# A fifth, narrower list of expert widths in front of four, in a top-k attention and mixture-of-experts kernel

**Trace summary.** The page is one execution under the profiler, slowest core; times in us unless marked ns, Lnnn a source line. Parts: engine busy times, 40 slices in busy tenths (PEclk is TensorE's granted clock), DMA queues, the critical chain, the costliest instruction groups (busy, mean ns, idle before and its releaser), DMA issues. The chain is left out here.

```text
span 450.5 us, 8693 instructions
## 1 busy us (share of the span) xinstructions
PE 396.5 (88%) x2769; PEld 341.6 (76%) x2769; DVE 286.2 (64%) x1399; ACT 238.4 (53%) x428; POOL 232.8 (52%) x225
## 2 busy tenths in 40 slices
PE   2986779989799799897788999999999999999993
PEld 1553547867587687686677888878899999999792
DVE  2599999999999999999899966501020202122210
ACT  2233468987887888888798883123112122131320
POOL 4045468889889789899899814302011101020310
PEclk9999977999999999999999999999999999999998
DMA  4213142033060240232100108968999776777400
GB/s 104 55 41 66 26 123 55 1 68 108 8 167 2 46 129 0 67 127 94 28 1 2 28 3 276 360 224 259 393 320 327 244 261 207 254 255 242 174 22 21
DMA packets 56354, 58.44 MB, mean 130 GB/s; under 512 B 37102, under 2 KB 37102, under 8 KB 56304
## 3 DMA queue, kind: packets, MB, share of 16 engines
q1 hardware_dynamic: 54128, 53.10, 38.1%
q0 software_dynamic: 2176, 4.73, 2.9%
HBM read 45.99 MB, written 13.92 MB: 133 GB/s over the span
## 5 line engine op out<-in xcount | busy, mean ns | idle before, releaser
L515 POOL TENSOR_TENSOR rest<-below,scores 128x576 f32<-128x576 f32 x69 | 96.2, 1411 | 45.0 <-DVE below L1239 45.0
L705 PE MATMUL ps_o<-v_aug,pT 128*128 128x128 f32 (+2 forms) x800 | 100.9, 275 | 0.7 <-ACT pT L1050 0.7
L705 PEld LDWEIGHTS ps_o<-v_aug,pT 128*128 128x128 f32 (+1 forms) x800 | 93.9, 181 | 2.2 <-issue 1.3
L520 POOL TENSOR_TENSOR probs<-scores,probs 128x576 f32<-128x576 f32 x66 | 93.0, 1426 | 1.0 <-ACT probs L1026 1.0
L1140 ACT ACTIVATE scores<-ps_s 128x288 f32<-128x288 f32 x64 | 26.1, 411 | 104.8 <-PE ps_s L943 102.0
L1174 DVE MAX8 cand<-scores 128x8 f32<-128x96 f32 x432 | 72.4, 241 | 12.1 <-ACT scores L1000 12.0
L676 PE MATMUL ps_t<-ident,probs 128*128 128x128 f32 x360 | 54.7, 284 | 21.1 <-ACT pT L1050 15.2
L676 PEld LDWEIGHTS ps_t<-ident,probs 128*128 128x128 f32 x360 | 39.4, 143 | 36.2 <-issue 19.9
L943 PE MATMUL ps_s<-scores 128*128 128x192 f32 (+3 forms) x448 | 66.5, 306 | 0.0
L943 PEld LDWEIGHTS ps_s<-scores 128*128 128x128 f32 x448 | 64.4, 191 | 1.0 <-issue 0.7
L584 POOL DMA_INDIRECT out_dram<-yo,numbers x15 | 13.8, 919 | 96.7 <-DVE yo L1515 77.8
(11 more groups left out here) (156 smaller groups left out, 399.4 us busy)
## 6 DMA issues: line engine op xcount, KB each, us to landing
w_sb<-in_moe_w_dram SPq DMA_DIRECT2D x9, 2048.0 KB
scores<-in_moe_w_dram SPq DMA_DIRECT2D x7, 2048.0 KB, 13.0
dispatched<-empty SPq DMA_DIRECT2D x18, 257.0 KB, 4.0
scores<-dispatched SPq DMA_DIRECT2D x21, 192.8 KB
out_dram<-empty SPq DMA_DIRECT2D x9, 256.0 KB, 2.6
q_nat<-in_q_dram SPq DMA_DIRECT2D x16, 128.0 KB, 2.4
k_nat<-in_k_dram SPq DMA_DIRECT2D x16, 128.0 KB, 2.4
v_aug<-in_v_dram SPq DMA_DIRECT2D x16, 128.0 KB, 2.4
```

The costliest lines, as they stand in the source:

```text
L515: nc.gpsimd.tensor_tensor(rest[:, n % 3, :], below[:, n % 3, :], score_tile(n), ALU.mult).then_inc(rest_ready, 1)
L520: nc.gpsimd.tensor_tensor(probs[:, n % PROBS, 0:S], score_tile(n), probs[:, n % PROBS, 0:S], ALU.subtract).then_inc(masked_ready, 1)
L705: last = nc.tensor.matmul(dst, lhs, v_aug[:, g % 2, c, h, 0:width], start=(c == 0), stop=(c == TT - 1))
```

**Old kernel.**

| | before |
|---|---|
| time, median of 3 runs | 451.02 us (449.84 to 452.3) |
| span of the profiled execution | 450.5 us |
| TensorE matmul busy | 396.5 us (88%), 2769 instructions |
| VectorE busy | 286.2 us (64%) |
| ScalarE busy | 238.4 us (53%) |
| GpSimd busy | 232.8 us (52%) |
| matmuls of the w1 product, one with 192 columns, 128 to 192 columns in all | L943, 448 of them, 66.5 us |
| matmuls of the w2 product, 156 to 192 columns | L961, 320 of them, 50.5 us |

**Computes.**

```python
# attention: q, k, v are (2, 8, 576, 64) f32
scores = scale * q @ k.T
kth    = 32nd largest of each row
attn   = softmax(where(scores >= kth, scores, -1e9)) @ v
# mixture of experts: x is the attention output as (1152, 512)
logits = x @ w_gate                      # 8 experts
e      = argmax(logits); gate = softmax(logits)[e]
disp[e, pos] = x                         # at most capacity = 288 tokens for an expert
h = relu(disp @ w1[e])                   # w1: (8, 512, 1024)
y = h @ w2[e]                            # w2: (8, 1024, 512)
out[token] = gate * y[e, pos]            # tokens over capacity stay 0
```

**Patch.** One more list is put in front of the four, so there are five copies of the expert code on TensorE. Its first width is 96, and so the code that places the first expert's rows from the attention output directly (`hot`) is now used by the first two lists. The tables of limits that VectorE fills and compares grow from 3 x 8 to 4 x 8 entries.

```diff
-    WIDTHS = [[128, 192, 192, 192, 180, 156, 128, 128],
+    WIDTHS = [[96, 188, 188, 184, 176, 144, 120, 104],
+              [128, 192, 192, 192, 180, 156, 128, 128],
               [192, 256, 216, 192, 180, 156, 144, 132],
               [CAP, CAP, 264, 240, 216, 180, 156, 144],
               [CAP, CAP, CAP, CAP, CAP, CAP, 232, 192]]
-    assert WIDTHS[0][0] == P and all(P < widths[0] for widths in WIDTHS[1:]) and max(WIDTHS[0]) <= CAP and len(FIRST_PARTS) == NSUB and BOOST > 2 * E * (N + 1)
+    LEADS_HOT = 2
+    assert all((widths[0] <= P) == (n < LEADS_HOT) for n, widths in enumerate(WIDTHS)) and max(WIDTHS[0]) <= CAP and len(FIRST_PARTS) == NSUB and BOOST > 2 * E * (N + 1)
@@ def narrowest(n, profiles):
                 if len(profiles) == 1:
-                    experts(profiles[0], n == 0)
+                    experts(profiles[0], n < LEADS_HOT)
                     return
                 with pe.If(misfitting < n + 1):
-                    experts(profiles[0], n == 0)
+                    experts(profiles[0], n < LEADS_HOT)
                 with pe.Else():
                     narrowest(n + 1, profiles[1:])
```

**Effect.** The kernel now needs 0.92% less time.

| | before | after |
|---|---|---|
| time, median of 4 runs | 451.66 us (449.84 to 452.87) | 447.83 us (447.07 to 448.53) |
| ratio to before, 95% interval | | 0.9908 [0.9882, 0.9934] |
| span of the profiled execution | 450.5 us | 446.8 us |
| idle of TensorE before the second expert's w2 product | 0.98 us | 0.1 us |

The kernel is faster by 3.8 us. The interval of the ratio stands for 3.0 to 5.3 us. The forecast was 446.5 us, with a range of 444.8 to 449.0. The 4.5 us less than the 451.02 us of before that it stands for would be within this interval too, so the time alone does not test the sum; the trace does.

A forecast was written before the change was run, and what follows sets the result against it. From 318.8 us TensorE was taken to bound the kernel without a gap, before that the landing of the second expert's w2. Savings of 4.7 us plus about 0.1, less 0.3 of loss, gave 446.5 us, range 444.8 to 449.0.

The forecast's parts named there:

- the sum: Columns times passes removed behind the landing of the second expert's w2: 5,888 at 0.80 ns, 4.7 us.
- One term of the sum: Seventh and last experts' w1 products, 8x64 and 24x64 columns times passes at 0.80 ns: 1.6 us.
- The forecast's share for those places: Second to sixth experts: 4x64, 4x128, 8x128, 4x128 and 12x128 columns times passes removed, at 0.80 ns.
- about 0.1 us for shorter transposes: Transposes of slightly fewer rows were to add about 0.1 us to the gain.
- the 0.80: Price in ns per column and pass on TensorE, from 64 passes: 10.43 us at 192 columns, 7.14 at 128.
- so I expect none: TensorE passes below 128 columns: no floor from loading 128 stationary columns, so they keep getting cheaper.
- 0.3 us of loss: Allowance for the third expert's w2 load starting up to about a microsecond sooner and sharing bandwidth with the awaited transfer.
- a gain of about 3: Case of a floor at 112 ns a pass below 128 columns: the gain shrinks by 1.6 us to about 3.
- The counter-example: Eight passes of 96 columns in 0.66 us, 82 ns each against 112 ns at 128, taken as showing no floor.
- the first expert's 1.6 us: First expert's 32x64 columns times passes, ending before the second expert's w2 lands and only lengthening that wait.

**Why the prediction held and where its sum was wrong.**

The kernel went from 451.66 to 447.83 us (ratio 0.9908, 95% interval 0.9882 to 0.9934). The forecast was 446.5 us, and its range, 444.8 to 449.0, held the time. The direction was right, and so was the place of two thirds of the expected gain. One term of the sum did not exist. A forecast without that term, 448.1 us, lies within the same range, so the range's having held says nothing for the term.

**The main cause.** The gain is the smaller number of token columns in the second to sixth experts (192 to 188, 192 to 188, 192 to 184, 180 to 176 and 156 to 144), which all had more than 128 columns before and still have after. With these five widths alone (the first, seventh and last put back to 128) the kernel took 447.32 us, ratio 0.9907 [0.9872, 0.9942], which is the whole gain. Between the start of the second expert's w2 product and the end of the last product TensorE works without a gap. That stretch took 124.40 us with the old widths in five lists, and 121.18 us with the five wide places changed: 3.22 us. The forecast's share for those places was (256 + 512 + 1024 + 512 + 1536) x 0.80 ns = 3.07 us, and about 0.1 us for shorter transposes. That is right through two small misses: a column above 128 costs 0.83 ns (10.43 us at 192 columns, 7.87 at 144), because the row at 128 that the 0.80 was drawn through lies on the floor, and the transposes of the chain became only about 0.03 us shorter.

**The step that failed: "so I expect none" for a floor below 128 columns.** The forecast took 0.80 ns per column below 128 too and counted 8 x 64 and 24 x 64 for the last two experts, 1.6 us. Their w1 products measured 7.13 us at 120 columns and 7.12 us at 104, against 7.14 us each at 128. With only the first, seventh and last widths changed, the stretch took 124.35 us, 0.05 us less than with none. Take the 1.6 us off the sum and the forecast is 448.1 us, beside 447.83 measured. That it comes so near is in part luck: the forecast started from 451.02 us and the measured difference from 451.66, so it is a gain of 2.9 us beside a measured 3.8. The 2.9 us has in it 0.3 us of loss that did not show; without it the 3.2 us is what the stretch above gained. The forecast had named this case with its right size, "a gain of about 3", and then rejected it.

**Why it was rejected.** The counter-example was eight transposes with 96 moving and 128 stationary columns at 82 ns each. A transpose here is not the same instruction pair as a product pass. The weight loads of the kernel before, from 285 us on, show it (form, count, busy us, mean ns of one):

```profile
L943 PEld LDWEIGHTS ps_s<-scores 128*128 128x128 f32 x448 | 64.4, 191 | 1.0 <-issue 0.7 <-ACT scores L1129 0.2
...
L871 PEld LDWEIGHTS ps_t<-ident,scores 96*128 96x128 f32 x52 | 5.1, 141 | 1.3 <-DMA scores<-dispatched 0.7 <-issue 0.5
```

Both load 128 stationary columns, the product's in 191 ns and the transpose's in 141 ns. The transposes of the outputs, with fewer stationary columns, have 126 ns at 96 and 110 ns at 60:

```profile
L883 PEld LDWEIGHTS ps_o<-ident,scores 128*96 128x96 f32 x32 | 3.8, 126 | 0.2
...
L883 PEld LDWEIGHTS ps_o<-ident,scores 128*60 128x60 f32 x4 | 0.4, 110 | 0.0
```

That is about 0.45 ns a column, half the 0.86 ns of a product's load, and by an estimate from these rows about 58 ns for 128 columns: below the 82 ns, so such a load would not hold the transposes up. And a true product pass under 128 columns stood in the timeline of the kernel before, in the last step of attention:

```profile
278.02 1.28 PE L705 MATMUL ps_o<-v_aug,pT 128*128 128x128 f32 x10
280.01 1.34 PE L705 MATMUL ps_o<-v_aug,pT 128*128 128x73 f32 x10 [0.71 <-ACT pT L1050]
```

Ten passes of 73 columns took 1.34 us behind a short idle, ten of 128 columns 1.28 us. That row of the same kind of pass would have shown the floor without any experiment.

**What the floor is.** It is the load of the stationary columns, which goes on beside the passes (in the kernel before, over the 7.20 us of the last expert's w1 product, loads were busy for 7.18 us and passes for all of it) and holds successive passes about 111 ns apart for 128 of them. The evidence is one run of a kernel that leaves out parts of three w1 products, in each along another side. When the seventh expert moved only 64 token columns, its product still took 6.98 us (109 ns a pass). When the last expert's stationary tile had 64 columns in place of 128, its product at 104 moving columns fell from 7.12 to 5.85 us (91 ns a pass). With 64 rows in place of 128 in the first expert's product and the granted clock at 1.00, 34 passes took 3.96 us, as with all rows. Halving the stationary columns halves the rows of the output as well, and no run separates the two; that the load is what counts rests on its recorded time, which fell by 0.86 ns a column, 110 ns for 128. The Trainium skill, "TensorE: Matmul & The Clock Gate", section "LDWEIGHTS (loading the stationary operand)", states that the load takes the number of stationary columns divided by 1.2 in ns, and that the depth does not matter; that is an estimate of 107 ns for 128 columns. The distance between product passes agrees with it, at 109 to 112 ns and with no effect of the depth; the recorded time of a single load, 192 ns, is longer. The f32 transposes do not agree: with 128 stationary columns they ran at 82 ns.

**The first and second expert.** The forecast put the first expert's 1.6 us off the path. In fact there was nothing to put off: its w1 product took 7.41 us at 128 columns and 7.38 at 96, because of the same floor. So the fear that its earlier end would start a competing load a microsecond sooner (0.3 us of loss) had no ground either. The wait for the second expert's w2, 0.98 us before, was 0.1 us after, for two reasons of about equal size: the weights landed 0.41 us earlier (318.38 against 318.79 us; the transfer on the chain took 11.59 us in place of 12.87, but started later), and TensorE was ready 0.52 us later, since in this trace it had waited 0.87 us for the second expert's rows.

**The rest.** Of the 3.7 us between the two profiled spans, 3.27 lie in the stretch above and 0.41 in its earlier start. That start does not follow the widths: it came at 315.5, 317.4, 318.4, 318.8 and 319.5 us in the five kernels at full clock, and the two with identical widths had 317.4 and 318.8. Repeated runs of the kernel before spread over 4.1 us (449.58 to 453.71), and this start, with its 4.0 us, may be the reason; that was not tested. In three of those traces the weights were no longer what TensorE waited for last. The fifth list itself costs nothing that shows: with the old first list placed twice the kernel took 450.99 us, ratio 0.9999 [0.9975, 1.0024], and its stretch was the 124.40 us of before.

**What to carry to other kernels.**

Before narrowing the moving side of an f32 matmul, look at its stationary side: under a 128 x 128 tile a pass costs the larger of the load (111 ns here) and its moving columns (about 0.83 ns each here, from 10.43 us at 192 and 7.87 us at 144), so below about 130 columns almost nothing more is to be had. Take the price of a size from a row of the same kind of instruction; a transpose is not a precedent for a product, even with as many stationary and moving columns. When a narrower size is off the main stretch or under a floor, a list with only the wide places changed gives the same time and fits more inputs.

**What the runs showed that was not expected.**

In the kernel whose first expert's w1 product used 64 of the 128 rows of each weight tile, TensorE issued these passes without idle from 290.6 us on, and near 296 us the granted clock went from 1.00 to 0.50, that is from 2.4 to 1.2 GHz. The passes went from 11 to 6 per us, the product took 9.18 us, and ten passes of the next one, with all 128 rows, took 6.00 us where the kernel after took 4.46. The clock was back at 1.00 by 303 us (0.65 in the window from 302), while TensorE was still in that next product. In the five other kernels, with 128 rows, the granted clock was 1.00 in this whole stretch. The Trainium skill, "TensorE: Matmul & The Clock Gate", section "Part 1: The HAM clock gate", lists these two levels and gives the lower one for an idle or cold engine; here the records show TensorE busy throughout. It was seen in one run of one kernel, so that the halved rows were the reason is a guess.

Cutting the moving columns of the seventh expert's w1 product nearly in half, from 120 to 64, still brought 0.15 us (7.13 to 6.98), so the floor is not perfectly flat; 2 ns a pass remain unexplained.
